# Block sums of two heads in one product, the first pair's masking and transposes earlier, and six filler products

**Trace summary.** The page is one execution under the profiler, slowest core; times in us unless marked ns, Lnnn a source line. Parts: engine busy times, 40 slices in busy tenths (PEclk is TensorE's granted clock), DMA queues, the critical chain, the costliest instruction groups (busy, mean ns, idle before and its releaser), DMA issues.

```text
span 384.4 us, 7217 instructions
## 1 busy us (share of the span) xinstructions
PE 369.5 (96%) x2918; PEld 327.8 (85%) x2918; DVE 216.4 (56%) x460; ACT 165.8 (43%) x293; POOL 179.3 (47%) x114
## 2 busy tenths in 40 slices
PE   6798999899999999999999999999999999999996
PEld 3687787787889999999998888888888999998885
DVE  2458587689977999999732222120355735244222
ACT  1468588879995441634304434222255502011000
POOL 3154373489897700055048996650026576333000
PEclk9669899999999999999999999999999999999999
DMA  8957485700000000020300212340000010000222
GB/s 243 272 171 230 145 244 209 300 3 3 1 0 2 0 2 0 15 95 0 97 0 28 84 55 63 92 118 30 0 0 3 0 55 2 0 0 29 110 87 104
DMA packets 10287, 27.77 MB, mean 72 GB/s; under 512 B 1296, under 2 KB 2576, under 8 KB 9616
## 3 DMA queue, kind: packets, MB, share of 16 engines
q1 hardware_dynamic: 10256, 27.33, 22.4%
HBM read 24.18 MB, written 3.15 MB: 71 GB/s over the span
## 4 chain that ended last, share of the span: by engine, by line
PE 73%; DVE 13%; ACT 6%; issue 4%; DMA 2%; SPq 0%; POOL 0%; DVEq 0%; ACTq 0%; POOLq 0%
PE ps L1109 49%; PE ps L1145 4%; PE ps L1128 4%; PE ps L1270 3%; PE ps L1272 3%; PE ps L1271 3%; PE ps L1183 3%; DMA vs<-v_win 2%; DVE resid L986 2%; PE ps L1165 2%; DVE y L975 2%; DVE zr L970 1%; DVE zl L975 1%; ACT zi L703 1%; ACT ps L707 1%
## 5 line engine op out<-in xcount | busy, mean ns | idle before, releaser
L649 ACT ACTIVATE probs<-probs,negmax 128x120 f32<-128x120 f32 x96 | 29.9, 389 | 9.6 <-DVE negmax L867 9.6
L629 POOL TENSOR_TENSOR vnl<-vraw,vnh x12 | 16.9, 1443 | 34.8 <-ACT vnh L817 34.8
L1109 PE MATMUL ps<-wsh,vnl 128*128 128x384 f32 (+1 forms) x96 | 32.1, 334 | 0.0
L1109 PE MATMUL ps<-wsh,vnh 128*128 128x384 f32 (+1 forms) x96 | 32.1, 334 | 0.0
L1109 PE MATMUL ps<-wsl,vnh 128*128 128x384 f32 (+1 forms) x96 | 32.1, 334 | 0.0
L986 DVE TENSOR_TENSOR resid<-resid,ps 128x384 f32<-128x384 f32 (+3 forms) x28 | 25.2, 945 | 6.7 <-PE ps L1272 6.7
L1270 PE MATMUL ps<-w1h,x 128*128 128x384 f32 x72 | 24.1, 335 | 0.5 <-issue 0.5
L1270 PE MATMUL ps<-w0h,zh 128*128 128x384 f32 x72 | 24.2, 337 | 0.3 <-DVE t1l L992 0.3
L636 POOL TENSOR_TENSOR gl<-gated,gh 128x1536 fp32r<-128x1536 f32 x4 | 14.0, 3502 | 22.1 <-ACT gh L821 22.1
L821 ACT ACTIVATE gh<-gated 128x1536 fp32r<-128x1536 f32 x4 | 6.0, 1490 | 40.0 <-DVE gated L1092 40.0
L1062 DVE BATCH_NORM_STATS2 stats<-vraw 128x6 f32<-128x512 f32 x12 | 8.3, 689 | 26.0 <-ACT vraw L808 26.0
(11 more groups left out here) (158 smaller groups left out, 1152.3 us busy)
## 6 DMA issues: line engine op xcount, KB each, us to landing
vs<-v_win SPq DMA_DIRECT2D x8, 585.0 KB, 7.1
kt<-k_t SPq DMA_DIRECT2D x8, 400.0 KB, 5.8
qs<-q_t SPq DMA_DIRECT2D x8, 384.0 KB, 3.9
out<-resid SPq DMA_DIRECT2D x12, 256.0 KB, 2.0
t<-w_tokr SPq DMA_DIRECT2D x2, 1152.0 KB, 7.6
raw<-w_sg SPq DMA_DIRECT2D x8, 288.0 KB, 2.7
raw_in<-w_in SPq DMA_DIRECT2D x8, 256.0 KB, 2.8
wi<-w_toki SPq DMA_DIRECT2D x1, 1152.0 KB, 11.8
```

Source lines behind the costliest of these rows:

```text
L629: pool.tensor_tensor(rows(vnl[b], j, DM), rows(vraw[b], j, DM), rows(vnh[b], j, DM).bitcast(F32), ALU.subtract).then_inc(vnl_done, 1)
L649: last = act.activation(p, p, ACT.Exp, bias=negmax[s][:, j:j + 1], scale=-1.0)
L1109: last = pe.matmul(dst, a, b, start=n == 0, stop=n == len(every) - 1)
```

**Starting point.**

| what | us |
| --- | --- |
| median of 3 runs | 388.28 |
| the three runs | 382.13, 388.28, 389.76 |
| profiled execution, its time | 386.16 |
| its span | 384.4 |
| TensorE busy | 369.5 (96%) |
| VectorE busy | 216.4 (56%) |
| ScalarE busy | 165.8 (43%) |
| GpSimd busy | 179.3 (47%) |
| mean granted clock | 0.977 |

**Computes.**

```python
k_sum = k.reshape(B, H, nb, block, D).max(axis=3)
v_sum = v.reshape(B, H, nb, block, D).mean(axis=3)
scores_l = scale * np.matmul(q, k.transpose(0, 1, 3, 2))      # masked to |i - j| < 16
scores_s = scale * np.einsum('bhsd,bhnd->bhsn', q, k_sum) + np.log(block)
scores_all = np.concatenate([scores_l_m, scores_s], axis=-1)
a = np.exp(scores_all - np.max(scores_all, axis=-1, keepdims=True))
a = a / (np.sum(a, axis=-1, keepdims=True) + 1e-09)
return np.matmul(a, np.concatenate([v, v_sum], axis=2))       # B=2, H=8, S=768, D=64
```

**Patch.** Five things change. The values of the two heads lie side by side, with a one before the first and one after the second, so one product of 128 columns of weights gives the block sums of both heads. VectorE finds the second pair's key maximum after the first half's masking and not before it. The identity matrix, which the transposes need, is loaded before the second pair's keys. The transposes of the first half of the first pair are put before the loop, ahead of its block sums. And six filler products, each 128x128 on 512 columns of ones into a bank that nothing reads yet, are put between the first steps of TensorE: two after the first scores, one after the first transposes, one after the first block sums, one after the second pair's first scores where the transposes were.

```diff
         def pv(h):
             return ps[:, 6 + h, 0:HALF * 2 * DV].rearrange("p (t r d) -> p t r d", t=HALF, r=2)
+        def pv_values(h):
+            return ps[:, 6 + h, 0:HALF * 2 * DV].rearrange("p (t c) -> p t c", t=HALF)[
+                :, :, 1:1 + P].rearrange("p t (r d) -> p t r d", r=2)
...
             sp.dma_start(mask[:, :], mask_d).then_inc(mask_in, 16)
+            sp.dma_start(ident[:, :], ident_d).then_inc(ident_in, 16)
             load_k((1, 1, 0))
             load_v(0)
-            sp.dma_start(ident[:, :], ident_d).then_inc(ident_in, 16)
             load_q((1, 1, 0))
...
             key_max((0, 0, 0))
-            key_max((1, 1, 0))
             dve.wait_ge(mask_in, 16)
             dve.wait_ge(scores_done, 1)
             masked((0, 0, 0), 0)
+            key_max((1, 1, 0))
             dve.wait_ge(scores_done, 2)
             masked((0, 0, 0), 1)
...
                 for j in range(QTILES):
-                    for r in range(2):
-                        last = pe.matmul(block_sums(i)[D * r:D * r + D, 2 * j:2 * j + 2],
-                                         v[0:ROWS_V, (j * 2 + r) * DV:(j * 2 + r) * DV + D],
-                                         mask[0:ROWS_V, 3 * COLS:3 * COLS + 2], start=True, stop=True)
+                    last = pe.matmul(block_sums(i)[:, 2 * j:2 * j + 2],
+                                     v[0:ROWS_V, j * 2 * DV + 1:j * 2 * DV + 1 + P],
+                                     mask[0:ROWS_V, 3 * COLS:3 * COLS + 2], start=True, stop=True)
...
+            def keep_warm(n):
+                for _ in range(n):
+                    pe.matmul(ps[:, 6, :], x_nat[:, 0:P], x_nat[:, 0:DM], start=True, stop=True)
...
             query_key((0, 0, 0), 0)
             query_key((0, 0, 0), 1)
+            keep_warm(2)
+            pe.wait_ge(ident_in, 16)
+            turn((0, 0, 0), 0)
+            keep_warm(1)
             pe.wait_ge(mask_in, 16)
             sum_blocks((0, 0, 0)).then_inc(first_summed, 1)
-            pe.wait_ge(ident_in, 16)
+            keep_warm(1)
...
                 for h in range(2):
                     query_key(after(pair), h)
-                    turn(pair, h)
+                    if pair[0] or h:
+                        turn(pair, h)
+                    else:
+                        keep_warm(1)
```

More of the change, by code:

```diff
@@ L308, in pv @@
             return ps[:, 6 + h, 0:HALF * 2 * DV].rearrange("p (t r d) -> p t r d", t=HALF, r=2)
+        def pv_values(h):
+            return ps[:, 6 + h, 0:HALF * 2 * DV].rearrange("p (t c) -> p t c", t=HALF)[
+                :, :, 1:1 + P].rearrange("p t (r d) -> p t r d", r=2)
         def half_of(r, g):
             return QT * (r if g == 0 else 1 - r)
-        weights_summed = ps[:, 6:8, 0:HALF * 2 * DV].rearrange("p h (x d) -> p h x d", d=DV)[:, :, :, D]
+        weights_summed = ps[:, 6:8, 0:HALF * 2 * DV].rearrange("p h (t c) -> p h t c", t=HALF)[
+            :, :, :, 0:2 * DV:2 * DV - 1]
         def pieces(stage, n):
@@ L849, in mean @@
                     dve.wait_ge(vmean_spread, i - 1)
-                dve.tensor_scalar(vmean[s][ROWS_V:COLS, :].rearrange("p (r d) -> p r d", r=2)[:, :, 0:D],
-                                  turned_sums().rearrange("p (r d) -> p r d", r=2), 1.0 / BLOCK,
+                dve.tensor_scalar(vmean[s][ROWS_V:COLS, 1:1 + P], turned_sums(), 1.0 / BLOCK,
                                   None, ALU.mult).then_inc(vmean_done, 1)
@@ L878, in divide @@
                 dve.wait_ge(pv_done, i * 2 + 2)
-                dve.tensor_scalar(den[:, :].rearrange("p (h x) -> p h x", h=2), weights_summed, 1e-9,
+                dve.tensor_scalar(den[:, :].rearrange("p (h t r) -> p h t r", h=2, t=HALF), weights_summed, 1e-9,
                                   None, ALU.add).then_inc(den_done, 1)
@@ L888, in normalise @@
                     :, s * TPB + HALF * h:s * TPB + HALF * (h + 1), ds(m * P, P)]
-                dve.tensor_tensor(tiles.rearrange("p t (r d) -> p t r d", r=2), pv(h)[:, :, :, 0:D],
+                dve.tensor_tensor(tiles.rearrange("p t (r d) -> p t r d", r=2), pv_values(h),
                                   rden[:, HALF * 2 * h:HALF * 2 * (h + 1)].rearrange("p (t r) -> p t r", r=2)
@@ L1390 @@
     k_t[:, :, pad:pad + S] = channels_first(k)
-    v_pad = np.zeros((PAIRS, 2, KPAD, DV), np.float32)
-    v_pad[:, :, pad:pad + S, 0:D] = by_pair(v)
-    v_pad[:, :, :, D] = 1.0
-    v_win = np.stack([v_pad[:, :, QT * j:QT * j + ROWS_V] for j in range(QTILES)], axis=1)
-    v_win = v_win.transpose(0, 3, 1, 2, 4).reshape(PAIRS, ROWS_V, QTILES * 2 * DV)
+    v_rows = np.ones((PAIRS, KPAD, 2 * DV), np.float32)
+    v_rows[:, :, 1:1 + P] = 0.0
+    v_rows[:, pad:pad + S, 1:1 + P] = by_pair(v).transpose(0, 2, 1, 3).reshape(PAIRS, S, P)
+    v_win = np.stack([v_rows[:, QT * j:QT * j + ROWS_V] for j in range(QTILES)], axis=1)
+    v_win = v_win.transpose(0, 2, 1, 3).reshape(PAIRS, ROWS_V, QTILES * 2 * DV)
     r_halves, i_halves = [w.T.reshape(S, 2, CH).transpose(1, 0, 2) for w in (moe_w_tok_r, moe_w_tok_i)]
```

**Predicted.** Through the first 66 us the chain of waits was taken to run almost wholly on TensorE. Start 1.9 us plus block sums 1.5 us gave 3.4 us off 388.28: 384.9 us, range 379.0 to 389.0 us.

**After the run.** The changed kernel took 407.16 us (403.82 to 410.10, four runs) against 388.03 us for the kernel before, medians of four runs each: it is slower. The profiled execution has a span of 407.0 us against 384.4 us and a mean granted clock of 0.937 against 0.977.

A forecast was written before the change was run, and what follows sets the result against it.

The forecast's parts named there:

- The block sums: Attention pairs on TensorE: wide sums take 1.25 us instead of 1.50, about 0.25 us in each of six pairs, 1.5 us.
- stops: The 2.46 us stop inside a score stage at 36.85 us, put down to no engine: no change counted.
- The upper bound: Stage of wide block sums: 1.5 us, from 62 ns a record, twice the 31 ns of 64 columns of weights.
- The lower bound: Stage of wide block sums: 1.0 us, beside turned weights of 120 columns at 42 ns each.
- The clock behind the sums: TensorE after the first block sums: steps between fillers run at the upper level; no slowing by the sums was counted.
- The start: TensorE up to 26.68 us: fillers hold the clock up, third pair's scores near 22.4 us instead of 23.28; together about 1.9 us.
- the slow case: Six fillers fail to hold the clock, run at half speed (3.4 us), second stop (2.5): near 394 us; over 2% slower 0.04.

**Why the prediction was wrong.**

**The main cause.** The block sums of both heads in one product made the kernel slower, in two ways, and the second is the greater. A stage of them takes 2.77 us at the full clock instead of 1.50, some 10 us over the eight pairs; and TensorE's granted clock falls to 0.50 behind them, so that the scores, transposes and weighing that follow run at half speed. With the products of 64 columns put back, and all else of the change kept, the kernel took 386.19 us. With the wide products kept but moving 128 columns instead of 2, which left the granted clock at 1.00 through the layer, it took 389.09 us, where the changed kernel took 407.16: about 17 us are the clock's (means of 406.05 and 389.18 us). The two add up to more than the loss, in part because the stops of TensorE in the kernel before (one of 2.46 us) and in the one with the sums put back (four, 3.1 us together), and the slow steps behind them, are missing where the sums are wide.

**The block sums: the wrong row was taken for their price.** The prediction put a stage of wide sums at 1.25 us, between 1.0 and 1.5, and counted a gain of 1.5 us over six pairs. It measured 2.77 us. The upper bound came from twice the 31 ns of an old record of 64 columns. But the old products alternate between the two halves of the array's columns. Ordered so that neighbours share a half (all 12 products of one head, then all 12 of the other), the same products took 2.69 us instead of 1.50, 56 ns a record. A product over all 128 columns has no other half to overlap with: 115 ns a record, about twice 56. That it is the loads of weights that overlap is inferred: the pace follows the columns of weights, and 126 more moving columns add only 0.11 us to a stage. The lower bound came from transposes that load 120 columns in 42 ns. Those work on 64 rows each, with the neighbour in the other half of the rows; that they are cheap for the like reason is likely, but no run changed their order. The trace of before held a nearer row: four full 128x128 transposes of the attention output (L1226) take 0.44 us, 110 ns each, which makes 24 x 110 = 2.6 us.

```profile
74.83 0.44 PE ps L1226 x4
```

The Trainium skill, "TensorE: Matmul & The Clock Gate", section "LDWEIGHTS (loading the stationary operand)", has a load take its number of columns divided by 1.2 in ns, whatever the rows; by that, as an estimate, 128 columns are 107 ns and 64 are 53 ns. The 115 and 56 ns a record lie within a tenth of it, and the 31 ns lie well below it. The same page of the Trainium skill, in Part 3, on packing small matmuls, lets a load run beside a product in flight only where the row groups differ. By that rule alone the two orders of the 64-column products, which use the same rows, would take the same time; they took 1.50 and 2.69 us, so the column half counts too, and the measurement decides.

**The clock behind the sums: put at nothing, without a reason.** The prediction treated the clock as a matter of waiting: fillers in the idle times hold it up, and then it stays. In the changed kernel TensorE waits for nothing from 15 to 85 us (5.00 us busy in each 5 us), and the clock falls in pair after pair. The case against the loads of weights, or the length of the stage, as the whole cause is the kernel with 128 moving columns: it has the same loads, its stages of sums are 0.11 us longer, and its clock stays at 1.00 through the layer. So a stage that the profile counts as fully busy had the clock fall behind it when each product moved 2 columns, and not when each moved 128. A pair costs 10.1 us in the changed kernel, 7.4 us with 128 moving columns (26.53 to 33.91 us) and 6.0 us before. Of the 4.1 us that were added, 1.6 are the sums themselves, with part of them at the lower level, and 2.5 the steps behind.

The clock's fall is not a fixed answer to a stage. With the wide sums alone in the old kernel it fell behind a stage that starts at 20.62 us, stayed at 1.00 through the pairs behind the next two (29.40 and 36.67 us), and fell in every pair after those. With the products of 64 columns in the order of one head after the other, it fell behind the first two stages, held through the pair behind the third, at 29.14 us, and fell again from about 40 us. With the 1.50 us stages of the alternating order, once the clock was up, it fell in no pair that ran without a stop. What decides it from pair to pair was not settled.

**The start: undone by the wide sums, and given back without them.** The prediction had the fillers keep the clock up to the third pair's scores, near 22.4 us instead of 23.28, and a gain of 1.9 us. (There are five fillers, ten records in the trace, and the working adds up five; the title and the slow case below speak of six.) In the changed kernel the clock fell behind the first wide sums, to 0.50 from 15 to 20 us, and those scores start at 28.16 us. With the sums put back the fillers did what they were meant to: the clock was 1.00 from 10 to 20 us, where it was 0.60 before, and the third pair's scores start 3.0 us earlier than before. Fillers were cheaper than reckoned: at the full clock their records stand 0.43 us apart, not 0.85, which was read off the very first products. But the attention layer ends only 0.2 us earlier, and the kernel is at 0.9958 (0.9882 to 1.0033) of the one before. The prediction counted stops, stretches in which TensorE does nothing and the trace names no engine to wait for, as unchanged: one of 2.46 us before. With the sums put back there are four of note, 0.62, 1.34, 0.34 and 0.83 us, and behind three of them the lower clock (0.83 in each 10 us from 20 to 50 us). With 128 moving columns none shows in the loop. That goes a good part of the way to explain that that kernel is only 2.9 us above the one with the sums put back, although its eight stages cost some 8 x 1.38 = 11 us more: the stops add up to 3.1 us, and the slow steps behind them cost more still. What these stops are was not tried.

**The way to a slower time** that the prediction named, six fillers at half speed and a second stop (near 394 us), is not what happened: some fillers did run at the lower level, behind the wide sums, but the wide sums alone, without any filler, took 404.96 us.

**What to carry to other kernels.**

Where hardly any columns move, two small products that use different column halves of the array can be cheaper than one full product with both sets of weights: here 125 ns a tile (1.50 us for 12) against 231 ns (2.77 us for 12). Price a new product from a row of the same shape, all rows and all columns, and ask of a cheap row whether its neighbour works in the other half. And a stage that loads many weights and moves few columns can have the clock fall behind it while the profile shows TensorE fully busy, as in this kernel's pairs; read the granted clock of the steps behind, and compare the duration of the same step in several pairs.

**What the runs showed of the hardware that was not expected.**

- Products of 128 columns of weights take 115 ns a record with 2 moving columns and 120 ns with 128 (2.77 and 2.88 us for 24): 126 columns more add 4 per cent to such a stage.
- Moving those surplus columns is worth about 17 us here, with the granted clock at 1.00 through the layer (medians of 389.09 against 407.16 us).
- The order of the same 24 products of 64 columns, alternating between the column halves or all of one half first, changes their stage from 1.50 to 2.69 us at a granted clock of 1.00.
- The first products of all, on ones, show records 0.85 us apart while the granted clock reads 1.00; the same products as fillers, from 8.6 us on in the changed kernel, show 0.43 us at that reading. The reading of the first microseconds does not fit the durations there.
